# Clears dealt to two queues, first rows turned from the ring, and the next rows copied amid the W2 split

## The edit

- The clears of layer 1 are dealt as experts 0 to 3 on SyncE, ahead of its load of the first rows, and 4 to 7 on ScalarE, which no longer waits for the scatters. In layer 2 SyncE writes 0, 6 and 7 ahead of the first load and ScalarE 1 to 5. Before, SyncE wrote 0 ahead of the load and 5 to 7 behind it, and ScalarE wrote 1 to 4.
- TensorE turns the first rows of a layer from the ring's first slot, without VectorE's copy. SyncE's refilling of the ring then waits until that is done.
- Idle transposes: ahead of layer 1, 28, then 9 behind each of the six last scatters issued (semaphore handed), then 24, where there were 50 and 24. Ahead of layer 2, 30, then 12 behind the tables and 30 behind the last scatter, where there were 20, and 4 behind the rows' arrival.
- VectorE does two of the four parts of the W2 split ahead of the copy of the next rows to xa, and two behind it.

```diff
@@ -310,7 +310,7 @@
         t_chain = sem("t_chain")
         cnt_mm = sem("cnt_mm")
         ob_free = sem("ob_free")
-        sent = sem("sent")
+        sent, handed = sem("sent"), sem("handed")
         def pad_regions(eng, m, experts):
 
             eng.wait_ge(counts[m], 1)
@@ -379,7 +379,7 @@
                     load_v(h + 1)
 
             for m in range(2):
-                pad_regions(sp, m, range(1))
+                pad_regions(sp, m, range(E // 2) if m == 0 else (0, *range(E // 2 + 2, E)))
                 sp.wait_ge(tables[m], 1)
                 tiles = sp.value_load(tend_i[m][0:1, E - 1:E], min_val=E, max_val=MAXT)
                 first = sp.value_load(row_i[m][0:1, 0:1], min_val=0, max_val=NR * RS - PN)
@@ -390,7 +390,6 @@
                     sp.wait_ge(ob_free, 1)
                 sp.wait_ge(pad_first[m], 16)
                 sp.dma_start(xring[:, 0:ROW], xs[ds(first, PN), :]).then_inc(x_in[m], 16)
-                pad_regions(sp, m, range(E // 2 + 1, E))
 
                 def load_x(i, slot):
                     row = sp.value_load(row_i[m][0:1, ds(i, 1)], min_val=0, max_val=NR * RS - PN)
@@ -400,6 +399,7 @@
                 for n in range(1, XR):
                     sp.wait_ge(x_in[m], 16 * n)
                     load_x(n, n)
+                sp.wait_ge(xt_done[m], 1)
                 with sp.Fori(0, tiles - (XR - 1)) as i:
                     slot = sp.value_load(ring_i[0:1, ds(i, 1)], min_val=0, max_val=XR - 1)
                     sp.wait_ge(xa_done[m], i + 1)
@@ -465,7 +465,9 @@
                     first_w2_low(SPLIT_IN.index(h))
                 if h in SCATTER_IN:
                     scatter_rows(*SCATTER_IN[h])
-            scatter_rows(B - 1)
+            for t in range(TB):
+                scatter_rows(B - 1, [t])
+                pool.sem_inc(handed, 1)
 
 
             def scatter_tile(i):
@@ -713,7 +715,10 @@
             pe.wait_ge(wr_in, 32)
             pe.wait_ge(rt_acc, B)
             nc.tensor.matmul(PS[0:1, 5, 0:NR], onesb[:, 0:1], Raccb[:, :], start=True, stop=True).then_inc(cnt_mm, 1)
-            keep_busy(50, TR)
+            keep_busy(28, TR)
+            for t in range(TB):
+                pe.wait_ge(handed, t + 1)
+                keep_busy(9, TR)
             for u in range(2):
                 pe.wait_ge(rt_scat[u], 16 * TB * (B // 2))
             keep_busy(24, TR)
@@ -723,6 +728,13 @@
                 pe.wait_ge(xa_done[m], i + 1)
                 for d in range(DC):
                     last = transpose(PS[:, XTB, d * PN:(d + 1) * PN], xa[:, d * PN:(d + 1) * PN])
+                last.then_inc(xt_done[m], 1)
+
+            def trans_first(m):
+
+                pe.wait_ge(x_in[m], 16)
+                for d in range(DC):
+                    last = transpose(PS[:, XTB, d * PN:(d + 1) * PN], xring[:, d * PN:(d + 1) * PN])
                 last.then_inc(xt_done[m], 1)
 
             def up(m, i, s):
@@ -773,7 +785,7 @@
 
             for m in range(2):
                 pe.wait_ge(tables[m], 1)
-                trans_x(m, 0)
+                trans_first(m)
                 start = 0
                 for e in range(E):
                     w = m * E + e
@@ -801,9 +813,11 @@
                     keep_busy(8, TR)
                     pe.wait_ge(rt_acc, start + (B + 1))
                     nc.tensor.matmul(PS[0:1, LB, 0:NR], onesb[:, 0:1], Raccb[:, :], start=True, stop=True).then_inc(cnt_mm, 1)
-                    keep_busy(20, TR)
-                    pe.wait_ge(x_in[1], 16)
-                    keep_busy(4, TR)
+                    keep_busy(30, TR)
+                    pe.wait_ge(tables[1], 1)
+                    keep_busy(12, TR)
+                    pe.wait_ge(ob_free, 1)
+                    keep_busy(30, TR)
 
 
         @block.scalar
@@ -926,10 +940,7 @@
                 nc.scalar.activation(toe[:, 0:1], tos[:, 0:1], ACT.Exp, scale=-1.0).then_inc(t_exp, 1)
 
             for m in range(2):
-                if m == 0:
-                    for u in range(2):
-                        act.wait_ge(rt_scat[u], 16 * TB * (B // 2))
-                pad_regions(act, m, range(1, E // 2 + 1))
+                pad_regions(act, m, range(E // 2, E) if m == 0 else range(1, E // 2 + 2))
                 act.wait_ge(tables[m], 1)
                 act.wait_ge(xt_done[m], 1)
                 nc.scalar.copy(xT, PS[:, XTB, 0:DM].rearrange("p (c n) -> p c n", c=DC)).then_inc(xt_out[m], 1)
@@ -1131,10 +1142,10 @@
                 if ins is not None:
                     ins.then_inc(rt_chain, 1)
 
-            def w2_low(m, w, before):
+            def w2_low(m, w, before, chunks):
 
                 s = w % W2S
-                for c in range(WCH):
+                for c in chunks:
                     f = slice(c * WF, (c + 1) * WF)
                     dve.wait_ge(w_hi[m], before + (c + 1))
                     ins = vec.tensor_tensor(W2L[s][:, f, :], W2R[s][:, f, :], W2H[s][:, f, :].bitcast(f32),
@@ -1277,13 +1288,15 @@
                     w = m * E + e
                     end = dve.value_load(tend_i[m][0:1, e:e + 1], min_val=e + 1, max_val=MAXT)
                     with dve.Fori(start, end) as i:
+                        if w + 1 < 2 * E:
+                            w2_low(m, w + 1, i * WCH + (WCH if m == 0 else 0), range(WCH // 2))
                         slot = dve.value_load(ring_i[0:1, ds(i + 1, 1)], min_val=0, max_val=XR - 1)
                         dve.wait_ge(x_in[m], i * 16 + 32)
                         dve.wait_ge(xt_done[m], i + 1)
                         dve.wait_ge(xk_done[m], i + 1)
                         vec.tensor_copy(xa, xring[:, ds(slot * ROW, ROW)]).then_inc(xa_done[m], 1)
                         if w + 1 < 2 * E:
-                            w2_low(m, w + 1, i * WCH + (WCH if m == 0 else 0))
+                            w2_low(m, w + 1, i * WCH + (WCH if m == 0 else 0), range(WCH // 2, WCH))
                         h_low(m, i, 0)
                         h_low(m, i, 1)
                         if m == 0:
```

## The program it belongs to

```python
q_pool = q.reshape(B, H, S // 2, 2, D).mean(axis=3)          # B, H, S, D = 4, 8, 1152, 64
scores = scale * np.matmul(q_pool, k.transpose(0, 1, 3, 2))
attn = softmax(scores); x = (attn @ v) as [B * S/2, H * D]

# layer 1: rows with x @ w_skip > 0 only; the others keep x
e_idx = np.argmax(xc @ w_gate, axis=1); gate_w = the softmax probability of e_idx
y[mask] = gate_w[mask, None] * (np.maximum(xc[mask] @ w1[e], 0.0) @ w2[e]); out = xc + y

# layer 2: every row
e_idx = np.argmax(x @ w_gate2, axis=1); eom = 1.0 / (1.0 + np.exp(-(x @ w_output_gate)))
out[mask] = gate_w[mask, None] * eom[mask, e, None] * (np.maximum(x[mask] @ w1[e], 0.0) @ w2[e])
```

## Baseline

| stretch of the span | what runs | TensorE busy, us | granted clock |
|---|---|---|---|
| whole span | | 1108.2 (96%) | 0.98 |
| 574 to 578 | idle transposes | 4.00 of 4 | 0.50 |
| 578 to 582 | idle transposes, last scatters issued | 3.72 of 4 | 0.85, then 1.00 |
| 582 to 584 | waiting for the last scatter | 0.19 of 2 | 1.00 |
| 598 to 602 | first tile, layer 1 | 2.05 of 4 | 1.00 |
| 602 to 610 | first tile, layer 1 | 8.00 of 8 | 0.63, 0.50, 0.58 |
| 828 to 834 | waiting for the last scatter and the first rows of layer 2 | 0.00 of 6 | 1.00, then 0.65 |
| 834 to 842 | first tile, layer 2 | 7.26 of 8 | 0.50, 0.57 |
| 848 to 852 | first tile, layer 2 | 2.80 of 4 | 1.00 |

### One profiled run, no edit

How to read it: one execution, slowest core, us unless ns; L and a number is a source line. 1 busy time by engine, 2 the same in 40 slices (tenths; PEclk the granted TensorE clock), 3 DMA queues, 4 the chain that set the end, 5 groups by cost and what they waited for, 6 DMA issues and landing times.

```text
span 1151.4 us, 22128 instructions
## 1 busy us (share of the span) xinstructions
PE 1108.2 (96%) x7821; PEld 934.3 (81%) x7821; DVE 740.1 (64%) x1706; ACT 534.6 (46%) x945; POOL 454.2 (39%) x339
## 2 busy tenths in 40 slices
PE   7999999999999999999779999999699999999996
PEld 6777777777777777777578999988689999999995
DVE  7766667786778777787336777676545556555641
ACT  3566655555555555554224444444143533453420
POOL 0768877677876777767610000000000000000000
PEclk8999999999999999999899999999889999999998
DMA  5262225223322223211549214265492372141100
GB/s 129 65 227 73 62 73 146 62 73 87 89 78 77 75 76 101 72 42 32 188 154 352 78 37 175 96 243 210 170 339 88 144 285 90 41 170 37 46 10 15
DMA packets 74398, 132.61 MB, mean 115 GB/s; under 512 B 11040, under 2 KB 29472, under 8 KB 74320
## 3 DMA queue, kind: packets, MB, share of 16 engines
q10 hardware_dynamic: 26240, 69.22, 16.5%
q1 hardware_dynamic: 43424, 50.58, 16.4%
q0 software_dynamic: 4656, 11.79, 2.9%
HBM read 106.12 MB, written 19.24 MB: 109 GB/s over the span
## 4 chain that ended last, share of the span: by engine, by line
PE 87%; DVE 5%; issue 2%; DMA 2%; POOL 2%; DVEq 0%; ACT 0%; ACTq 0%; SPq 0%; POOLq 0%
PE PS L733 21%; PE PS L584 13%; PE PS L553 9%; PE PS L501 8%; PE PS L563 7%; PE PS L568 7%; PE PS L750 6%; PE PS L746 6%; PE PS L747 6%; PE PS L621 1%; DVE W2L L1140 1%; PE PS L597 1%; PE PS L765 1%; PE PS L612 1%; POOL arena_a L443 1%
## 5 line engine op out<-in xcount | busy, mean ns | idle before, releaser
L443 POOL TENSOR_TENSOR arena_a<-arena_a,arena_p 128x576 f32<-128x576 f32 x224 | 334.2, 1492 | 91.9 <-ACT arena_p L849 72.8
L1036 DVE TENSOR_REDUCE mx<-PS 128x1 f32<-128x384 f32 (+1 forms) x480 | 246.8, 551 | 114.5 <-PE PS L553 110.7
L733 PE MATMUL PS<-moe,W 128*128 128x128 f32 x2432 | 281.3, 277 | 2.4 <-ACT moe L935 2.4
L733 PEld LDWEIGHTS PS<-moe,W 128*128 128x128 f32 x2432 | 278.4, 193 | 4.8 <-ACT moe L935 3.0
L849 ACT ACTIVATE arena_p<-PS 128x576 f32<-128x576 f32 x288 | 187.6, 653 | 144.4 <-PE PS L568 143.0
L563 PE MATMUL PS<-QHT,KA 128*128 128x288 f32 x576 | 187.0, 329 | 0.0
L553 PE MATMUL PS<-KA,QHT 128*128 128x384 f32 (+1 forms) x480 | 176.2, 368 | 1.8 <-DVE mx L1036 1.8
L568 PE MATMUL PS<-QLT,KB 65*128 65x288 f32 x576 | 171.1, 301 | 0.3 <-ACT QLT L860 0.3
L821 ACT CAST W2H<-W2R 128x1024 fp32r<-128x1024 f32 x148 | 144.3, 1048 | 52.0 <-PE PS L750 41.2
L1140 DVE TENSOR_TENSOR W2L<-W2R,W2H 128x1024 fp32r<-128x1024 f32 x144 | 166.4, 1218 | 0.0
L584 PE MATMUL PS<-arena_p,arena_a 128*64 128x288 f32 x1152 | 160.5, 414 | 0.0
(11 more groups left out here) (174 smaller groups left out, 1174.7 us busy)
## 6 DMA issues: line engine op xcount, KB each, us to landing
W<-in_moe_w ACTq DMA_DIRECT2D x16, 2048.0 KB, 14.6
W2R<-in_moe_w ACTq DMA_DIRECT2D x16, 2048.0 KB
moe<-xs SPq DMA_DIRECT2D x40, 258.0 KB, 2.7
arena_a<-in_k SPq DMA_DIRECT2D x32, 288.0 KB, 2.9
arena_a<-in_v SPq DMA_DIRECT2D x32, 288.0 KB, 2.7
KB<-KA SPq DMA_DIRECT2D x32, 288.0 KB, 3.1
arena_a<-in_q SPq DMA_DIRECT2D x32, 256.0 KB, 3.2
xs<-padrow SPq DMA_DIRECT2D x8, 258.0 KB, 3.3
```

The lines of the kernel that those rows point to most:

```text
L443: nc.gpsimd.tensor_tensor(Acc[u], Acc[u], P[u][:, t, :], ALU.add).then_inc(acc_step, 1)
L733: last = nc.tensor.matmul(PS[:, HB + f // 4, (f % 4) * PN:(f % 4 + 1) * PN], W1[s][:, d, f * PN:(f + 1) * PN], xT[:, d, :], start=(d == 0) ...
L1036: vec.reduce_max(mx3[0:n, t, c:c + 1], PS[0:n, MXB + b % 2, 0:KB_], AX.X).then_inc(pr_max, 1)
```

## A guess before measuring

Where the change acts, it took the kernel as bound by TensorE's waits at the starts of layers 1 and 2, not a busy engine. Gains of 5.1, 4.5 and 0.3 us total 9.9, giving 1140.0 us, range 1136.5 to 1145.0.

## Measured

Run time stayed within half a per cent, down by 0.27%.

The changed kernel takes 1148.65 us (median of 20 runs, 1145.11 to 1152.03); 20 runs of the kernel before, taken beside it, have a median of 1151.8 us. The ratio is 0.9973, with a 95% interval of 0.9964 to 0.9982: faster by 0.27%, some 3 us, where 9.9 were forecast. The profiled execution took 1149.29 us with a span of 1147.5 us.

A forecast was written before the change was run, and what follows sets the result against it.

The forecast's parts named there:

- The start of layer 1 with its first tile: Start of layer 1: earlier copies of first and second rows and a fuller clock save 5.1 us.
- the terms, 0.1, 1.9 and some 3: Layer 1 start: first matmuls 0.1 us sooner, TensorE's 1.9 us idle gone, stretch at full clock some 3 us shorter.
- the rest of layer 1: Within layer 1: next rows turned close behind their copy, register loads moved under the split; 0.3 us gained.
- the start of layer 2 with its first tile: Start of layer 2: full clock 2.4 us, earlier turn 1.4, hTl wait 1.2, less 0.5 for the scatter; 4.5 us gained.
- the 106 idle transposes as the only limit: Ahead of layer 1: 82 end near 585.4, the last 24 near 588.2; first matmuls at 589.35, 0.1 us sooner.
- the strongest way to the other side: Both starts: crowded scatters, late transposes, slow clocks, and 0.3 us lost in some 18 tiles; about 1153 us; slower 0.03.
- The gain in the first tile: Layer 1, first tile: TensorE's 1.9 us idle goes, and the half-clock stretch becomes some 3 us shorter.
- the clock was right and the start was not: Layer 2 start: clock whole, 64 matmuls 9.65 to about 7.25 us; turn of first rows about 1.4 us earlier.
- 1.4 us sooner less 0.5 for a delayed scatter: Layer 2 start: turn from cold transposes comes about 1.4 us earlier; extra clears may delay the last scatter by 0.5 us.

## Afterwards

### Why the prediction was right in its direction and wrong in its size

The main cause: the change forecast at 9.9 us brought 3 (1148.65 against 1151.8 us, ratio 0.9973), above all because the clears of layer 1, now written while the last attention rows are being scattered, hold those scatters back by 4.3 us, and nothing of layer 1 can start before they have landed. With the clears of layer 1 alone put back the changed kernel takes 1146.56 us, a ratio of 0.9948: 2.1 us less by the medians, 3.0 us less by the two profiles. With those clears alone moved the kernel before gains nothing (1152.72 us, ratio 1.0005). The 3 us that are left are what one part of the change brings by itself, moving the ring copy (VectorE's copy of the next rows from the ring to xa) between the second and third part of the W2 split (1149.17 us, ratio 0.9968).

In the profiled executions, counted from the first of the last six scatters, the changed kernel is 4.7 us shorter. The start of layer 1 with its first tile gained 1.1 us, where 5.1 were forecast (the terms, 0.1, 1.9 and some 3, add up to 5.0); the rest of layer 1 gained 0.1, where 0.3 were forecast; the start of layer 2 with its first tile gained 3.5, where 4.5 were forecast. The other 1.6 us between 4.7 and the 3.15 of the medians lie in the choice of two single executions and in the attention stage ahead, and stay unexplained.

- **The step that failed: the last scatter of layer 1 was counted as landing when it did before.** The prediction put no term for it, took the 106 idle transposes as the only limit, had them end near 588.2, after the first rows' arrival, and put the first matmuls 0.1 us sooner than before. That needed the last scatter to land 2.8 us after its issue. It took 7.1 us. The first 82 transposes ended at 585.95, close to the 585.4 forecast, and TensorE then waited 3.02 us for the scatter. From the first of the last six scatters to the load of the first rows the time went from 9.33 to 13.66 us. The prediction had this mechanism as the strongest way to the other side ("the clears crowd the last scatters"), but its sum gave it no price in layer 1. The page before would have given a warning, not the size: of the 9.14 us from the first of the last six scatters to the landing of the last, the DMA engines were busy in 0.53, which leaves 4.3 us, and seven more clears (1.85 MB), at the 350 GB/s at which clears were written in 585 to 590, need 5.3 us. By this estimate about 1 us was to be lost, and 4.3 were.
- **Behind the scatter the idle transposes were the limit, as forecast.** The last 24 ran for 4.48 us instead of 2.81, since the clock fell to 1.2 GHz for a part of them behind the wait, and the turn of the first rows started at 593.28, 1.5 us after these had arrived. So the load of the first rows and the first matmuls are 5.59 us apart, as before, though ScalarE is no longer busy with clears when its copy is due. With the clears of layer 1 put back the turn starts at 590.76, 1.1 us after the rows' copy at 589.64, but ScalarE is busy with issuing clears until 592.25 and is the limit there. With the clears of both layers put back the 106 take 13.29 us without a gap and end at 586.07, before the copy at 587.16.
- **The gain in the first tile was right.** Forecast: the 1.9 us wait for the low half of the hidden rows goes, and with it some 3 us of half clock. Measured: from the first matmuls to the second tile's 20.01 us became 14.60. The kernel before with the ring copy moved amid the split, and nothing else, has 14.77 there and a clock of 1.00. With only the clears moved it has 14.63, since the next rows are loaded earlier too. Either part brings this gain alone, so that it counts once; the clears pay for it with a later start, the ring copy does not.
- **A cost in the second tile was not foreseen.** It went from 14.68 to 16.13 us. At the end of the first tile ScalarE issues three weight loads, the last issue alone taking 3.90 us, before it begins to round W2. Before, it issued them at the same point of the tile (the last took 4.37 us), but TensorE was at half clock there and came to the second tile later. Its rounding now starts 4.68 us behind the second tile's first matmul instead of 2.81. The ring copy stands behind two parts of the split, which wait for that rounding, and TensorE waits 1.1 us for the copy. The kernel before with only the clears moved shows the first half by itself: the rounding is as late (4.66 us), the copy is not behind it, and the second tile takes 15.78 us.
- **The rest of layer 1 gained more than the 0.3 us counted**, 1.55 us (193.78 to 192.23). It is the reordering again: 192.22 with it alone, 193.77 without it.
- **At the start of layer 2 the clock was right and the start was not.** The 64 matmuls went from 9.65 us to 7.41, as forecast, and the first tile from 16.92 to 13.19 us (3.7 against 3.6 forecast). That the idle transposes do this was argued, not shown by a run of its own, and it is not certain: with the same transposes but four of layer 1's clears held back, one profiled execution had the clock at 0.70 and 9.04 us for the 64. The first matmuls were to come 1.4 us sooner less 0.5 for a delayed scatter; relative to the last scatter but one they came 0.2 us later: 18.98 us against 18.78. The scatter was not delayed (3.1 us to its landing, 4.3 before). Instead SyncE issues three clears ahead of the load of the first rows, where it issued one, and the load comes 2.60 us after the table of tile rows that VectorE writes (the row table); with the clears of both layers put back it comes after 1.84. Its rows were there 3.7 us later instead of 3.0, eight clears standing beside them where there were five. So with the clears back the first matmuls come 6.30 us after the row table, with the change after 7.81 and in the kernel before after 7.84: the 1.4 us were there, and the clears took them.

The reference of the forecast was low as well: it was set against a median of 1149.89 us of three runs, while 20 runs of the same kernel have 1151.8. The measured time would lie outside a range moved up by these 1.9 us too. The attention stage, which nothing here touched, ended anywhere from 573.70 to 577.52 us (first of the last six scatters) in the profiled executions.

The Trainium skill, DMA: Bandwidth & Descriptors, section "Issuing engines are not separate DMA queues", says that transfers started by ScalarE, SyncE or GpSimd run on the same 16 DMA engines in the end and interleave. By that, clears on two other queues are no safer for a scatter than clears on its own. The traces agree that clears on other queues slow it: 2.8 us for the last scatter with one clear beside it, 3.6 with four, 7.1 with eight. The Trainium skill, DMA: Bandwidth & Descriptors, section "Queues, rings and completion order", says that the write that signals a transfer's completion lands only after every earlier write of that DMA engine, across its queues. That would hold the scatter's signal behind clears issued before it even if its own rows were through. The delay of 4.3 us is more than the 1 us that a plain sharing of bandwidth comes to by the estimate above, but no run here tests what makes up the difference.

### What to carry to other kernels

Before moving background transfers earlier, look at what is in flight at the new place and what waits for it: where they were, the clears held ScalarE's copy of the first rows back by 1.0 us, and they cost 4.3 us beside the scatters that gate the stage. When a change has several parts, lay the profiles side by side between events that occur in both, and put one part back at a time: here a small reordering on VectorE is worth the whole net gain by itself, and the dealing of layer 1's clears costs 2 to 3 us. A queue has a length too: three clears ahead of a load on SyncE put that load off by 0.8 us although the data it waited for were there. And an engine that is made ready earlier is only worth what the next order allows: the first tile's 5.4 us met a ScalarE that issues loads for 4 us, and 1.5 us of it went back.

### What the runs showed of the hardware that was not expected

- The cost of the clears beside the scatters is far from proportional: the last scatter is on the chain for 2.77 us with one clear, 3.57 with SyncE's four and 7.11 with eight.
- A load of 258 KB, which takes 2.7 us in the median of a kernel's 40, took 6.94 us when it was issued 2.6 and 3.0 us behind two weight loads of 2048 KB each. The first matmuls of layer 2 had started 1.3 us sooner, and the second tile started 3 us later.
- An issue of a load is not always short: the last of ScalarE's weight loads at the end of the first tile kept its queue for 3.90 us in the changed kernel, 4.37 us in the one before and up to 4.80 us in the others, where most issues take 0.4 to 0.6 us. What holds it was not tried.
